# Linear attention and two MLPs: narrower attention buffers, first weights split during attention, raw loads ahead of stores, VectorE's rests in pieces

## The diff under test

The attention buffers are laid out anew: one buffer of k_in and q_in instead of two; v_one holds nine tiles and one more, each 65 columns wide, instead of nine 130 wide (only the middle tile, which has rows of both heads, takes two neighbours); w_diag lies in x; s_raw and up_w1 lie outside the shared space. The key-value sum is one matmul of 130 columns and eight of 65. GpSimd forms the sums and rests of weight block 0 in unit 0, ScalarE their tops; the top of block 1 is split in the last unit, and the rest of the order around the end of attention is new. In the first blocks of the MLPs, raw loads are issued ahead of the stores, block sums come ahead of the rests of x, and the second w_out block of the gated MLP is split earlier. ScalarE takes three quadrants of hid in one instruction and one by itself, and VectorE's rests of g and differences of x are done in pieces between the sums of the down results.

```diff
+        s_raw = ctx.enter_context(nc.sbuf_tensor("s_raw", [P, 4, 256], F32))
         up_w0 = ctx.enter_context(nc.sbuf_tensor("up_w0", [P, 2, OPS, 256], F32R))
+        up_w1 = ctx.enter_context(nc.sbuf_tensor("up_w1", [P, 2, OPS, 256], F32R))
+        w_diag = x[:, 0, 0:2 * DF].rearrange("p (g f) -> p g f", g=2)
...
-            k_in = sb("k_in", [P, 2, ROWS])
+            k_in = sb("k_in", [P, ROWS])
-            q_in = sb("q_in", [P, 2, ROWS])
+            q_in = sb("q_in", [P, ROWS])
-            k_feat = sb("k_feat", [P, 2, TILES, 2, 2, DF])
-            v_one = sb("v_one", [P, 2, 2, TILES, 2 * (D + 1)])
+            v_one0 = sb("v_one0", [P, 2, TILES + 1, D + 1])
...
         def set_v_one(engine, ops, s):
-            ops.memset(v_one[:, s], 0.0).then_inc(zeros_set[s], 1)
+            ops.memset(v_one[s][:, :, MID:MID + 2, :], 0.0).then_inc(zeros_set[s], 1)
...
         def _(pool):
-            nc.gpsimd.memset(w_diag[:], 0.0).then_inc(diag_zero, 1)
+            nc.gpsimd.memset(w_diag[0:D, 1, :], 0.0).then_inc(diag_zero, 1)
+            nc.gpsimd.memset(w_diag[D:P, 0, :], 0.0).then_inc(diag_zero, 1)
...
+            unit(lambda keys, m: rest(keys, 1, m), prepare_first)       # block_sums(0), blocks_rest(0)
             sums_rest(0)
-            dn_rest(0)
-            divide(UNITS - 1, 0, BATCHES - 1, 1)
+            with pool.Fori(0, BATCHES - 1) as b:
...
             block_sums(1)
+            divide(UNITS - 2, 0, BATCHES - 1, 0)
             blocks_rest(1)
             sums_rest(1)
+            divide(UNITS - 2, 1, BATCHES - 1, 0)
+            block_sums(2)
+            pool.wait_ge(kv_done, 2 * UNITS)
+            blocks_rest(2)
+            dn_rest(0)
+            sums_rest(2)
+            divide(UNITS - 1, 0, BATCHES - 1, 1)
+            dn_rest(1)
             divide(UNITS - 1, 1, BATCHES - 1, 1)
-            block_sums(2)
-            blocks_rest(2)
-            sums_rest(2)
-            dn_rest(1)
             for kind, n, q in steps():
                 blk, p, pairs = block_of(q)
                 if kind == "up":
+                    if n == U2 + 1:
+                        dn_rest(Q2 + 1)
+                    if n + 3 < US and prepared_up(n + 3) is not None:
+                        block_sums(prepared_up(n + 3))
                     if n == last_unit(blk) and blk + 1 < 2 * NB:
                         for i in range(OPS):
                             x_rest(blk + 1, i)
                     if n + 3 < US and prepared_up(n + 3) is not None:
-                        block_sums(prepared_up(n + 3))
                         blocks_rest(n + 3)
                         sums_rest(n + 3)
-                elif n + 2 < QS and prepared_dn(n + 2) is not None:
+                elif n + 2 < QS and prepared_dn(n + 2) is not None and n + 2 != Q2 + 1:
                     dn_rest(n + 2)
...
             with sp.Fori(0, BATCHES - 1) as b:
                 for s in range(2):
-                    sp.wait_ge(k_lo, CUTS * (2 * b + s) + CUTS)
-                    load_k(2 * b + s + 2, s)
-                    sp.wait_ge(q_lo, CUTS * (2 * b + s) + CUTS)
-                    load_q(2 * b + s + 2, s)
+                    sp.wait_ge(k_lo, CUTS * (2 * b + s + 2))
+                    load_k(2 * b + s + 2)
+                    sp.wait_ge(q_lo, CUTS * (2 * b + s + 2))
+                    load_q(2 * b + s + 2)
...
-                        keep_up(n + 3)
                         if prepared_up(n + 3) + 2 < PREP_UP:
                             load_blocks(prepared_up(n + 3) + 2)
+                        keep_up(n + 3)
...
-                            keep_dn(n + 2)
                             if prepared_dn(n + 2) + 1 < PREP_DN:
                                 load_rows(prepared_dn(n + 2) + 1)
+                            keep_dn(n + 2)
...
+                mm = nc.tensor.matmul(kv_ps[:, sign, 0:2 * D + 2], k_feat[s][:, MID, g, sign],
+                                      v_one[s][:, g, MID:MID + 2, :].rearrange("p e f -> p (e f)"),
+                                      start=True, stop=False, skip_group_check=True)
                 for t in range(TILES):
-                    mm = nc.tensor.matmul(kv_ps[:, sign, 0:2 * D + 2], k_feat[:, s, t, g, sign], v_one[:, s, g, t],
-                                          start=t == 0, stop=t == TILES - 1)
+                    if t != MID:
+                        e, at = (0, t) if t < MID else (1, t + 1)
+                        mm = nc.tensor.matmul(kv_ps[:, sign, e * (D + 1):(e + 1) * (D + 1)], k_feat[s][:, t, g, sign],
+                                              v_one[s][:, g, at, :], start=False, stop=t in (MID - 1, TILES - 1),
+                                              skip_group_check=True)
...
             def prepare_x(keys, m):
-                if keys and m == 0:
-                    blocks_top(0)
+                if keys and m == 1:
+                    blocks_top(1)
+                if keys and m == 2:
...
+                    x_top(0, 0)
+                if not keys and m == 0:
+                    sums_top(1)
+                if not keys and m == 1:
+                    x_top(0, 2)
...
+            def relu_rest(u):
+                act.wait_ge(sum_set, 5 * u + 5)
+                nc.scalar.activation(hid[:, u % 4, 1:4, :], hid[:, u % 4, 1:4, :], ACT.Relu).then_inc(relu_set, 1)
...
             unit(UNITS - 1, lambda g, r: invert(UNITS - 2, g, r), prepare_ops)
             x0_rest(3)
-            differ(0, 2)
+            x0_rest(4)
+            x0_differ(3)
+            x0_rest(5)
+            x0_rest(6)
             for r in range(PPB):
                 invert(UNITS - 1, 0, r)
-            x0_rest(4)
-            x0_rest(5)
-            differ(0, 3)
-            x0_rest(6)
...
             def g_rest(q, j):
                 u = units_of(q)[-1]
-                dve.wait_ge(g_hi, 2 * q + j + 1)
-                nc.vector.tensor_tensor(g_split[:, q % 2, 1, 2 * j:2 * j + 2, :], hid[:, u % 4, 2 * j:2 * j + 2, :],
-                                        g_split[:, q % 2, 0, 2 * j:2 * j + 2, :].bitcast(F32),
-                                        ALU.subtract).then_inc(g_lo, 1)
+                at = (2, 3, 0, 1)[j]
+                dve.wait_ge(g_hi, 2 * q + j // 2 + 1)
+                nc.vector.tensor_tensor(g_split[:, q % 2, 1, at, :], hid[:, u % 4, at, :],
+                                        g_split[:, q % 2, 0, at, :].bitcast(F32), ALU.subtract).then_inc(g_lo, 1)
...
                     for i in range(results):
-                        if late and p >= 0 and i == results // 2:
-                            g_rest(q + 1, 0)
-                        if late and i == results - 2:
-                            g_rest(q + 1, 1)
                         sum_up(q, i)
+                        if splits and results - 6 <= i < results - 2:
+                            g_rest(q + 1, i - results + 6)
+                        if differs and p == pairs - 3 and i >= results - 2:
+                            differ(blk + 1, 0, i - results + 2)
+                        if differs and p == pairs - 2 and i >= results - 2:
+                            differ(blk + 1, 2, i - results + 2)
+                        if differs and p == pairs - 1 and i < 2:
+                            differ(blk + 1, 3, i)
```

More of the change, by code:

```diff
@@ L136, in linear_attention_then_two_mlps @@
         k_hi, k_lo, q_hi, q_lo = sem("k_hi"), sem("k_lo"), sem("q_hi"), sem("q_lo")
-        k_landed = [sem(f"k_landed{i}") for i in range(2)]
+        k_landed = sem("k_landed")
         first_k_landed = [sem(f"first_k_landed{i}") for i in range(CUTS)]
-        q_landed = [sem(f"q_landed{i}") for i in range(2)]
+        q_landed = sem("q_landed")
         v_landed = [sem(f"v_landed{i}") for i in range(2)]
@@ L256, in divide, with rest @@
                                         ALU.mult).then_inc(x_ready, 1)
-            def rest(keys, u, m, s):
+            def rest(keys, u, m):
                 hi, lo, src, dst = (k_hi, k_lo, k_in, k_split) if keys else (q_hi, q_lo, q_in, q_split)
@@ L275, in unit @@
                 nxt(False, 2)
[L277 to L285, removed]
             def block_sums(n):
@@ L324, in x_rest, with prepare_first @@
                                         ALU.subtract).then_inc(x_lo, 1)
[L326 to L330, removed]
+            def prepare_first(g):
+                if g == 0:
+                    block_sums(0)
+                else:
+                    blocks_rest(0)
+            for m in range(CUTS):
+                rest(True, 0, m)
+            set_v_one(pool, nc.gpsimd, 1)
+            for m in range(CUTS):
+                rest(False, 0, m)
+            unit(lambda keys, m: rest(keys, 1, m), prepare_first)
             sums_rest(0)
-            dn_rest(0)
-            divide(UNITS - 1, 0, BATCHES - 1, 1)
+            with pool.Fori(0, BATCHES - 1) as b:
+                unit(lambda keys, m: rest(keys, 2 * b + 2, m), lambda g: divide(2 * b, g, b, 0))
```

(151 more changed lines are left out.)

201 lines of the change are left out of this document (82 added, 119 removed).

## What the kernel has to compute

```python
def phi(x):
    proj = np.einsum('bhsd,df->bhsf', x, w_phi)          # q, k, v: (4, 8, 576, 64), w_phi: (64, 128)
    proj = proj - np.max(np.abs(proj), axis=-1, keepdims=True)
    return np.concatenate([np.exp(proj), np.exp(-proj)], axis=-1)
q_p, k_p = (phi(q), phi(k))
kv = np.einsum('bhsf,bhsd->bhfd', k_p, v)
z = np.sum(k_p, axis=2)
num = np.einsum('bhsf,bhfd->bhsd', q_p, kv)
den = np.einsum('bhsf,bhf->bhs', q_p, z)[..., None] + 1e-06
x = heads side by side of num / den                       # (2304, 512)
r = np.maximum(x @ w_in, 0.0); x = (r * r) @ w_out        # w_in (512, 2048), w_out (2048, 512)
gate = 1.0 / (1.0 + np.exp(-(x @ w_gate)))                # w_gate, w_val (512, 1536)
return (gate * (x @ w_val)) @ w_out2                      # w_out2 (1536, 512)
```

## The kernel as it stood

| | us | busy share of the span |
|---|---|---|
| median of three runs | 1094.47 (1094.38 to 1095.36) | |
| the profiled execution | 1094.67, span 1092.9 | |
| TensorE matmul (PE) | 1009.9 | 92% |
| VectorE (DVE) | 678.7 | 62% |
| ScalarE (ACT) | 446.1 | 41% |
| GpSimd (POOL) | 330.6 | 30% |

### Its profile

The page is one execution under the profiler, slowest core; times in us unless marked ns, Lnnn a source line. Parts: engine busy times, 40 slices in busy tenths (PEclk is TensorE's granted clock), DMA queues, the critical chain, the costliest instruction groups (busy, mean ns, idle before and its releaser), DMA issues.

```text
span 1092.9 us, 15661 instructions
## 1 busy us (share of the span) xinstructions
PE 1009.9 (92%) x5856; PEld 961.0 (88%) x5856; DVE 678.7 (62%) x984; ACT 446.1 (41%) x752; POOL 330.6 (30%) x245
## 2 busy tenths in 40 slices
PE   7999999746999999999999957999999999999998
PEld 6999999646989899999999956888879999799997
DVE  6787888745666755566556643656666556655555
ACT  4777777634534343424524423333132112221111
POOL 4233332467560600006002375867150000500000
PEclk9999999967999999999999988999999999999999
DMA  6222230056656454544643625676658555476531
GB/s 176 67 76 76 87 101 0 17 214 264 255 213 269 164 212 174 184 172 145 217 169 132 225 79 210 250 275 237 241 183 287 181 206 201 172 282 230 188 131 58
DMA packets 45215, 191.77 MB, mean 175 GB/s; under 512 B 22240, under 2 KB 24288, under 8 KB 32096
## 3 DMA queue, kind: packets, MB, share of 16 engines
q1 hardware_dynamic: 45152, 190.92, 49.1%
HBM read 134.81 MB, written 56.10 MB: 175 GB/s over the span
## 4 chain that ended last, share of the span: by engine, by line
PE 81%; issue 6%; DVE 5%; POOL 4%; ACT 2%; DMA 1%; SPq 0%; DVEq 0%; ACTq 0%; POOLq 0%
PE y_ps L630 15%; PE bd_ps L609 13%; PE ab_ps L609 13%; PE y_ps L634 12%; PE kv_ps L502 6%; PE a_ps L609 6%; PE d_ps L609 5%; PE num_ps L531 5%; PE proj_ps L488 4%; DVE x L1052 1%; DVE g_split L1035 1%; PE q_tr_ps L513 1%; DVE x_diff L990 1%; DMA d_raw<-w_out 1%; POOL up_w L309 1%
## 5 line engine op out<-in xcount | busy, mean ns | idle before, releaser
L630 PE MATMUL y_ps<-g_split,dn_w 128*128 128x384 f32 x1152 | 209.8, 337 | 13.8 <-DVE x L1052 11.8
L630 PEld LDWEIGHTS y_ps<-g_split,dn_w 128*128 128x128 f32 x1152 | 199.0, 188 | 22.0 <-DVE x L1052 16.8
L609 PE MATMUL ab_ps<-x_ops,up_w 128*128 128x384 f32 x900 | 176.6, 342 | 29.7 <-ACT hid L815 23.6
L1052 DVE TENSOR_TENSOR x<-y_ps,x 128x384 f32<-128x384 f32 (+1 forms) x258 | 152.8, 600 | 77.6 <-PE y_ps L630 50.5
L609 PEld LDWEIGHTS ab_ps<-x_ops,up_w 128*128 128x128 f32 x900 | 161.6, 192 | 32.9 <-issue 23.4
L609 PE MATMUL bd_ps<-x_ops,up_w 128*128 128x384 f32 x900 | 167.7, 337 | 0.9 <-DVE hid L1030 0.9
L1030 DVE TENSOR_TENSOR hid<-bd_ps,hid 128x384 f32<-128x384 f32 x150 | 82.9, 557 | 132.5 <-PE bd_ps L609 99.3
L634 PE MATMUL y_ps<-dn_w,g_split 128*128 128x512 f32 x648 | 155.3, 395 | 5.8 <-DVE x L1052 5.2
L609 PEld LDWEIGHTS bd_ps<-x_ops,up_w 128*128 128x128 f32 x900 | 158.9, 190 | 1.2 <-DVE hid L1030 1.2
L634 PEld LDWEIGHTS y_ps<-dn_w,g_split 128*128 128x128 f32 x648 | 119.5, 188 | 37.7 <-DVE x L1052 9.3
L842 ACT CAST g_split<-hid 128x768 fp32r<-128x768 f32 x84 | 70.2, 836 | 120.0 <-DVE hid L1067 115.7
(11 more groups left out here) (67 smaller groups left out, 1216.4 us busy)
## 6 DMA issues: line engine op xcount, KB each, us to landing
up_w<-up_kept SPq DMA_DIRECT2D x40, 1792.0 KB, 7.4
up_kept<-up_w SPq DMA_DIRECT2D x20, 1792.0 KB, 6.6
dn_w<-dn_kept SPq DMA_DIRECT2D x28, 1024.0 KB, 4.8
dn_kept<-dn_w SPq DMA_DIRECT2D x14, 1024.0 KB, 6.7
d_raw<-w_out SPq DMA_DIRECT2D x14, 512.0 KB, 7.5
q_in<-q_t SPq DMA_DIRECT2D x8, 576.0 KB, 4.2
out<-x SPq DMA_DIRECT2D x18, 256.0 KB, 6.2
v_one<-v_n SPq DMA_DIRECT2D x32, 128.0 KB, 2.4
```

Source lines behind the costliest of these rows:

```text
L609: mm = nc.tensor.matmul(bank[u % 2], up_w[u % 3][:, wp, a, k * P:(k + 1) * P], x_ops[:, i, xp, k, :], start=i < 3 and k == 0 and m == 0, s ...
L630: mm = nc.tensor.matmul(y_ps[:, o % 2, 0:HALF], dn_w[:, q % 2, wp, c, n % KC * P:(n % KC + 1) * P], g, start=c == 0 and m == 0, stop=c == ...
L1052: nc.vector.tensor_tensor(to, of, to, ALU.add).then_inc(y_summed, 1)
```

## A guess before measuring

The prediction took TensorE to bound the kernel nearly everywhere. Its gains, 12 + 26 + 10 + 7 + 2 = 57 us, less 3 for extra work in attention, gave 54 us less: 1040 us, range 1015 to 1064.

## Timing with the edit

Faster: a run takes 2.3% less time than it did.

The changed kernel takes 1069.05 us (median of four runs, 1066.85 to 1071.57) against 1094.43 us, a ratio of 0.9767 with a 95% interval of 0.9744 to 0.979: 25.4 us less. Forecast were 1040 us, 54 less. The profiled execution took 1071.57 us (span 1069.7), the slowest of the four.

The account below looks back on a forecast made before the run.

Parts of the forecast that it names:

- The narrow key-value matmuls: Attention sums: 256 of 288 matmuls go from 130 columns to 65; 512 records save 24 ns each, 12 us.
- The passage to the first MLP: In 200 to 260 us: of TensorE's 30 us idle 22 come back, and 4 of the slow clock, 26 us.
- The passage to the gated MLP: In 630 to 690 us, 20 us idle: loads and block sums going first give 10 us.
- The waits between down results: TensorE waits 17 us for VectorE's sums when a long rest stands among them; quarter rests give 7 us.
- The start: At the kernel's start, TensorE waits 5.5 us for the split of w_phi; smaller memsets give 2 us.
- The price of the extra work in attention: During attention, the work GpSimd and ScalarE get in addition costs 3 us.
- The way to the other side: Attention's single key and query buffer: seven units each standing still two landings lose 59 us, about 1100 us; held unlikely.

## Looking back

### Why the prediction was wrong

The direction was right; the size was more than twice too large: 54 us less were forecast, 25.4 came. The main cause of the 25.4 us is that weight blocks 0 and 1 are split during attention: with the splits of the first three blocks in their order of before the kernel took 1082.26 us, 13.2 more than the 1069.05 of the change, and the whole loss lay ahead of the second up unit. Second are VectorE's rests in pieces, 5.6 us (1074.66 us with the rests in halves), and the place of one split at the passage to the gated MLP, 4.7 us (1073.77 us with that split at its old place; 7.0 us in the trace). These parts were undone one by one, and their sum need not be the whole.

What failed are two steps, the pace of the narrow matmuls (12 us) and the idle time taken back at the passage to the first MLP (22 us), and 11.5 us of losses that the sum did not have.

- **The narrow key-value matmuls, 12 us forecast, gave 0.** The forecast took a pace of 83 ns from three transposes of 128 columns, against 107 for the wide key-value records. That reading was wrong: it divided the time up to the next group of another kind by three. By the length of the group the transposes start 0.11 us apart, as the key-value records do, so that the trace showed no faster pace. Eighteen records take 1.93 us before and after, and with all of them 130 columns wide again sixteen take 1.70 us, against 1.71. The Trainium skill, "TensorE: Matmul & The Clock Gate", section "LDWEIGHTS (loading the stationary operand)", puts a load at columns / 1.2 ns: an estimate by it is 107 ns for 128 columns, and the trace agrees to within 6 ns for transposes and key-value sums alike. That the load is what holds the pace is not isolated by any run.
- **The passage to the first MLP, 26 us forecast (22 of idle time and 4 of the slow clock), gave 15.7** from the first up unit to the third, or 13.6 net of what attention lost. The 4 us came about: outside of waits this stretch takes 31.3 us before and 27.0 after, at a granted clock of 0.72 and 0.83 in 200 to 260 us. The idle time is the step that failed: it fell by 11.4 us, not by 22. The forecast gave the hole to GpSimd's amount of work. The largest hole is one of order: TensorE waits for a 0.5 us copy, which stands on ScalarE behind the top of block 3's sums, which waits for GpSimd, which has waited 8.2 us for a top that stands on ScalarE behind the first unit's activations. This hole was 16.2 us and is 14.7. With only block 3's tops put behind the copy it falls to 4.3 us, of which 3.2 come back as a wait for VectorE; the kernel then takes 1063.38 us. The Trainium skill, "TensorE: Matmul & The Clock Gate", section "Architectural detail: the array is 16× 32×32, not 1× 128×128", calls ScalarE's and VectorE's queues strict FIFO. The trace agrees: the 0.5 us copy that stands behind work it does not need is this kernel's price for that.
- **Not foreseen: losses of 6.1, 3.2 and 2.2 us.** ScalarE now does one unit's squares and tops ahead of the next unit's copy. At the starts of the second and third block that costs TensorE 3.8 and 2.3 us; with the copy ahead again the kernel took 1061.57 us, 7.5 less. At the last unit of the first MLP the pieces of the differences of x stand ahead of the sums that TensorE waits for, and 3.2 us are lost; no run isolates that, nor the 2.2 us in the gated MLP. The prediction priced the new orders of ScalarE and VectorE only where they help.
- **The passage to the gated MLP, 10 us forecast, gave 9.3.** The size was right by luck, as the reason given was mostly another. It named raw loads behind stores and block sums behind rests. With the stores first again the kernel took 1068.65 us, no more than the change, and the passage was 1.9 us longer in the trace. What counts is that ScalarE no longer stands 13.8 us for a raw w_out block that has not landed, with the first copy of the gated MLP behind it; with that split at its old place 7.0 of the 9.3 us are gone. A hole of 8.3 us comes later, at the new place.
- **The waits between down results, 7 us forecast.** The waits for VectorE's sums fell by 12 us, and the insides of the first MLP's blocks gained 11.8. The pieces explain 2.8 us of these waits: with the rests in halves they are 7.8 us, against 17.0 before and 5.0 after, and the kernel takes 5.6 us more. So the reason given, shorter pieces, is the smaller part. The larger part goes with a rest of 128x768 that lasts 0.95 us with GpSimd idle and 1.24 to 2.72 alongside its subtractions: 31 of 84 ran alongside before, and with the halves in the new order 20 took that long. This is read from the traces; no run isolates it.
- **The start, 2 us forecast, gave 0.** The wait for the split of w_phi is 5.5 us before and after: VectorE's memset and the other queue were done earlier, and the split still begins at 4.2 us (4.0 before).
- **The price of the extra work in attention, 3 us forecast, measured 2.2 to 5.1**: the first up unit starts at 208.41 us without it and at 210.6 to 213.6 in the profiled runs with it.
- **The way to the other side**, the single key and query buffer, did not come: in 60 to 150 us TensorE is busy 89.92 of 90 us.

### What to carry to other kernels

Read the pace of a record from the starts of records of one kind, a group's length less one record over the number less one: the time to the next group depends on what that group is, 28 ns here where the pace was 110. Where a wide engine waits for a very short instruction, read what stands ahead of that instruction on its engine and what each of those waits for. Here such an order held a hole of 14.7 us, and opening one link of the ring of waits gave 5.7 us of it. When an order is changed to help one passage, walk every other place where the same loop body meets a boundary.

### What the runs showed of the hardware

- Matmul records with fp32 operands and 128x128 weights start 0.11 us apart at 65, 128 (transposes) and 130 columns in this kernel at full clock, and 0.16 us apart at 192.
- A VectorE subtraction of 128x768 with two inputs in SBUF lasts 0.95 us in all 53 cases in which no GpSimd elementwise instruction runs beside it, and 1.24 to 2.72 us in all 31 in which one does (kernel before). The trace shows that they go together; no run takes GpSimd away.
- The end of attention in the profiled runs with the new order of attention lies between 210.6 and 213.6 us, and the time of the changed kernel spreads over 4.7 us, where the one before spread over 1.1 in the same call and over 3.5 in another.
